# States scanned one step later, between the two scans of alpha, and x of five pairs stored by halves

**Profile.** One profiled execution on the slowest core, in us unless ns is written; L12 is line 12 of the kernel. 1 busy time (PEld: TensorE's weight loads), 2 busy tenths in 40 slices (PEclk: granted clock), 3 DMA queues, 4 the chain that ended last, 5 costly groups with the idle time before them and its releaser, 6 DMA issues.

```text
span 535.3 us, 11805 instructions
## 1 busy us (share of the span) xinstructions
PE 521.7 (97%) x4142; PEld 513.7 (96%) x4142; DVE 442.9 (83%) x800; ACT 287.7 (54%) x607; POOL 73.0 (14%) x65
## 2 busy tenths in 40 slices
PE   7999898999999999999999999999999999999997
PEld 7888888899999999999999999999999999999997
DVE  8999997898897667776686878899898889889875
ACT  4888887666534343343443643546455554545353
POOL 5888886000000000000000000000000000000000
PEclk9999999999999999999999999999999999999999
DMA  8799886276311110302044011202020211201011
GB/s 324 283 345 346 301 297 217 80 239 216 114 59 60 31 59 11 118 15 69 15 148 148 1 45 45 89 2 90 0 88 1 87 43 45 73 15 47 0 45 44
DMA packets 37163, 56.93 MB, mean 106 GB/s; under 512 B 3328, under 2 KB 27392, under 8 KB 37120
## 3 DMA queue, kind: packets, MB, share of 16 engines
q1 hardware_dynamic: 34000, 51.65, 28.9%
q10 hardware_dynamic: 3120, 4.72, 2.5%
HBM read 42.20 MB, written 14.16 MB: 105 GB/s over the span
## 4 chain that ended last, share of the span: by engine, by line
PE 93%; issue 2%; SPq 2%; DMA 1%; DVE 1%; ACT 0%; POOL 0%; ACTq 0%; DVEq 0%
PE y_bank L1447 26%; PE y_bank L1506 19%; PE theta_bank L1493 9%; PE x_bank L1493 9%; PE y_bank L1477 7%; PE theta_bank L1434 6%; PE weighed L1348 5%; PE x_sum L1308 4%; PE x_sum L1323 2%; PE turned L1335 2%; SPq L718 1%; PE x_bank L1422 1%; PE turned L1353 1%; PE x_sum L1294 1%; DMA a_in<-in_a_rows 1%
## 5 line engine op out<-in xcount | busy, mean ns | idle before, releaser
L1506 PE MATMUL y_bank<-first_w,z 128*128 128x384 f32 x576 | 109.6, 335 | 0.0
L1506 PEld LDWEIGHTS y_bank<-first_w,z 128*128 128x128 f32 x576 | 101.2, 188 | 0.0
L1447 PE MATMUL y_bank<-first_w,z 128*128 128x384 f32 x432 | 78.0, 337 | 0.1
L1447 PE MATMUL y_bank<-rest_w,z 128*128 128x384 f32 x432 | 76.9, 336 | 0.0
L1447 PEld LDWEIGHTS y_bank<-first_w,z 128*128 128x128 f32 x432 | 74.5, 188 | 0.3 <-issue 0.3
L1447 PEld LDWEIGHTS y_bank<-rest_w,z 128*128 128x128 f32 x432 | 74.7, 188 | 0.0
L1023 ACT ACTIVATE out_rows<-theta_bank 128x386 f32<-128x386 f32 x32 | 15.8, 494 | 50.9 <-PE theta_bank L1493 50.9
L1253 DVE TENSOR_SCALAR x_rows<-out_rows,taps 128x384 f32<-128x384 f32 x64 | 26.9, 420 | 19.5 <-ACT out_rows L1023 19.4
L1434 PE MATMUL theta_bank<-theta_w,x_t 128*128 128x384 f32 x216 | 41.6, 336 | 0.2 <-DVE x_t L1144 0.2
L1256 DVE SCALAR_TENSOR_TENSOR x_rows<-out_rows,taps,x_rows 128x384 f32<-128x384 f32 x64 | 39.6, 619 | 2.3
L1260 DVE SCALAR_TENSOR_TENSOR z_full<-out_rows,taps,x_rows 128x384 f32<-128x384 f32 x64 | 39.6, 619 | 2.3
(11 more groups left out here) (126 smaller groups left out, 973.2 us busy)
## 6 DMA issues: line engine op xcount, KB each, us to landing
a_in<-in_a_rows SPq DMA_DIRECT2D x15, 390.0 KB, 5.7
k_in<-in_k_rows SPq DMA_DIRECT2D x15, 384.0 KB, 5.3
q_in<-in_q_rows SPq DMA_DIRECT2D x14, 384.0 KB, 5.2
v_in<-in_v_tokens SPq DMA_DIRECT2D x16, 288.0 KB, 4.6
x_in<-x_scratch SPq DMA_DIRECT2D x24, 192.0 KB, 2.5
y<-x_all SPq DMA_DIRECT2D x7, 576.0 KB, 3.3
u_scratch<-u_sum ACTq DMA_DIRECT2D x6, 576.0 KB, 3.5
u_first<-u_scratch SPq DMA_DIRECT2D x4, 577.5 KB, 4.4
```

The costliest lines, as they stand in the source:

```text
L1447: ins = pe.matmul(y_bank[2 * d + half][:, 0:HALF], z[s % 2][part][zp][:, d * P:(d + 1) * P], mixing_w(part, wp, s)[:, half_tokens(half)], ...
L1506: ins = pe.matmul(out_bank[half][t][:, 0:MODEL], g[k % 4][gp][:, t * P:(t + 1) * P], out_w[wp][f], start=f == 0 and i == 0, stop=f == FF_T ...
```

**Starting point.**

| what | before |
|---|---|
| time, median of 3 | 536.63 us (536.6 to 539.88) |
| the profiled execution | 536.98 us, span 535.3 us |
| granted TensorE clock | 1.00 |
| PE busy | 521.7 us (97%) |
| DVE busy | 442.9 us (83%) |
| ACT busy | 287.7 us (54%) |
| POOL busy | 73.0 us (14%) |
| mean DMA rate | 106 GB/s |

**Computes.**

```python
for t in range(S):
    state = alpha[:, :, t, :, None] * state + np.einsum('bhd,bhe->bhde', k[:, :, t], v[:, :, t])
    y[:, :, t] = np.einsum('bhd,bhde->bhe', q[:, :, t], state)
...
# second layer, x = y as (4, 768, 384)
theta = x @ w_theta
zr, zi = x * cos(theta), x * sin(theta)
u = x + w_tok_r @ zr + w_tok_i @ zi
u = u + relu(u @ w_ch)
# third layer, d_ff = 1024
h = relu(u @ w_in);  gate = sigmoid(conv3(h));  out = (h * gate) @ w_out
```

**Change tried.** Five things are done. `scan_state` runs for o in place of p, right behind `scan_after`, with a third buffer for `state_decay`. `inside(o, 1)` moves behind the mask. `judge` and `place` move ahead of it, and `added` of that step waits until the sum is read. In `score`, the three turned keys that share a bank with `added_state` move to the end, behind the wait for the states. And x of pairs 0 to 4 is stored one half a step in steps 3 to 12, not one pair a step in steps 2 to 6; x of pairs 2, 3 and 4 is kept in places that pairs 10, 11 and 12 use later.

```diff
+STORED_FROM = 3
...
     def pair_step(i):
         p, o = i - 1, i - 2
         do.scan_after(i)
+        if o >= 0:
+            do.scan_state(o)
         do.scale_k(i)
         do.spread(i)
...
         if o >= 0:
             do.inside(o, 0)
-            do.inside(o, 1)
         if p >= 0:
             do.mask(p)
             do.mask_late(p)
             do.select(p)
+        if i == JUDGED_AT:
+            do.judge()
+            do.place()
+        if o >= 0:
+            do.inside(o, 1)
+        if p >= 0:
             do.added(p)
-            if i == JUDGED_AT:
-                do.judge()
-            do.scan_state(p)
-            if i == JUDGED_AT:
-                do.place()
...
-        if o >= 0:
+        for n in range(KEPT_LATE[0]):
+            for half in range(2):
+                if i == STORED_FROM + 2 * n + half:
+                    do.store_half(n, half)
+        if o > KEPT_LATE[-1]:
             do.store(o)
 
     def pair_tail():
         p, o = PAIRS - 1, PAIRS - 2
+        do.scan_state(o)
...
-        state_decay, state = (ring(x, 2, [P, HEAD_DIM, CHUNKS], on=part) for x in ("state_decay", "state"))
+        state_decay = ring("state_decay", 3, [P, HEAD_DIM, CHUNKS], on=part)
+        state = ring("state", 2, [P, HEAD_DIM, CHUNKS], on=part)
...
     def rows_of_x(o):
+
+        if 2 <= o < KEPT_LATE[0]:
+            return x_late[o - KEPT_LATE[0]]
...
+        def store_half(o, half):
+            x_copied.done(sp, 2 * o + half)
+            store_rows(o, x_stored[o % 2].sem, (half,))
...
         def keep(o, half):
             x_made.done(act, 2 * o + half)
-            if half == 0 and o not in KEPT_LATE:
+            if half == 0 and o > KEPT_LATE[-1]:
                 x_stored[o % 2].done(act, stored_ahead(o))
+
+            if half == 0 and o in KEPT_LATE[-3:]:
+                x_stored[o % 2].done(act, (o - KEPT_LATE[-3] + 2) // 2)
...
         def spread(i):
             after_done.done(act, i)
-            stated.done(act, i - 2)
-            act.activation(state_decay[i % 2][:, :, 0:ENTERED],
+            stated.done(act, i - 3)
+            act.activation(state_decay[i % 3][:, :, 0:ENTERED],
...
             spread_done.done(dve, i - 2)
+            capped.done(dve, i - 2)
...
         def added(p):
             if p == 0:
                 fill("keys")
             k_copied.done(pe, p)
+            if p == JUDGED_AT - 1:
+                pe.wait_ge(judged, 1)
...
         def judge():
             measured.done(pe, PAIRS - 1)
             capped.done(pe, PAIRS - 1)
+            k_copied.done(pe, JUDGED_AT - 1)
...
             weigh(1, 1)
-            stated.done(pe, p - 1)
-            for c in range(3):
-                keys(0, c)
-                keys(1, c)
+            keys(0, 0)
+            keys(0, 1)
+            weigh(1, 2)
+            keys(0, 2)
             keys(0, 3)
-            weigh(1, 2)
+            weigh(1, 3)
             keys(0, 4).then_inc(turned_first.sem, 1)
-            weigh(1, 3)
             weighed_first.done(pe, p)
             masked.done(pe, p - 1)
...
             weigh(0, 2)
             keys(1, 3)
+            keys(1, 4)
             weigh(0, 3).then_inc(scored.sem, 1)
-            keys(1, 4).then_inc(k_back.sem, 1)
+
+            stated.done(pe, p - 1)
+            keys(1, 0)
+            keys(1, 1)
+            keys(1, 2).then_inc(k_back.sem, 1)
```

More of the change, by code:

```diff
@@ L221 @@
 PLACES = """refill_piece score scan_after scale_k spread cap by_token inside scan_before scale_q mask mask_late select added
-scan_state high bring keep low theta_high theta_low compare waves refill judge place divert decide store store_late halve hold turn lower theta angle sines
+scan_state high bring keep low theta_high theta_low compare waves refill judge place divert decide store store_half store_late halve hold turn lower theta angle sines
 product round_z fill load load_first load_weight spare prepare mix sums end send join front gate split back_ff fetch""".split()
@@ L583, in layer @@
     theta_got, theta_high_done, theta_low_done = (signal("att_theta_" + x) for x in ("got", "high", "low"))
-    N_CONST, N_DVE_CONST = 7, 6
+    N_CONST, N_DVE_CONST = 7, 7
     def piece_loaded(n):
@@ L710, in decide, with store_rows @@
             to_batch[LAST] = sp.value_load(batch_of[LAST][0:1, 0:1], min_val=LAST, max_val=BATCH)
-        def store_rows(o, sem):
+        def store_rows(o, sem, halves=range(2)):
             b, first_head = o // PAIRS_PER_BATCH, 2 * (o % PAIRS_PER_BATCH)
             assert not to_batch or b in to_batch
-            for half in range(2):
+            for half in halves:
                 for g in range(2):
@@ L721, in store @@
         def store(o):
-            if o not in KEPT_LATE:
-                x_copied.done(sp, 2 * o + 1)
-                store_rows(o, x_stored[o % 2].sem)
+            x_copied.done(sp, 2 * o + 1)
+            store_rows(o, x_stored[o % 2].sem)
+        def store_half(o, half):
+            x_copied.done(sp, 2 * o + half)
+            store_rows(o, x_stored[o % 2].sem, (half,))
         def store_late(s):
@@ L816, in _ @@
         sp.sem_inc(c_got[0].sem, 16)
-        program(sp, Work(refill_piece=refill_piece, refill=refill, decide=decide, store=store, store_late=store_late, load_first=load_first,
+        program(sp, Work(refill_piece=refill_piece, refill=refill, decide=decide, store=store, store_half=store_half, store_late=store_late, load_first=load_first,
                          load=load, load_weight=load_weight, spare=spare, prepare=prepare, end=store_u, back_ff=back_ff))
@@ L1133, in scan_state @@
             dve.tensor_tensor_scan(state[p % 2][:, :, :].rearrange("p e c -> p (e c)"), added_state,
-                                   state_decay[p % 2][:, :, :].rearrange("p e c -> p (e c)"),
+                                   state_decay[p % 3][:, :, :].rearrange("p e c -> p (e c)"),
                                    0.0, ALU.add, ALU.mult).then_inc(stated.sem, 1)
@@ L1276, in _ @@
         dve.memset(resets_words[:, :], 0.0).then_inc(dve_const, 1)
-        for u in range(2):
+        for u in range(3):
             dve.memset(state_decay[u][:, :, ENTERED:], 0.0).then_inc(dve_const, 1)
```

**Effect.** New time over old: 0.9915, so faster.

The changed kernel took 532.82 us (median of 6, 532.05 to 533.39) where the kernel before took 536.96 us (median of 6, 536.6 to 539.88): a ratio of 0.9915, with a 95% interval of 0.9901 to 0.9928. Timed once more beside other runs, it gave 0.9892 (0.9877 to 0.9908). The gain is 4 to 6 us.

A forecast was written before the change was run, and what follows sets the result against it. VectorE was taken to set the pace of the pair steps, with TensorE just under it. Savings of 2.6 + 0.3 = 2.9 us gave 536.6 - 2.9 = 533.7 us, between 532.0 and 536.4, with chance 0.86 for within 1%.

The forecast's parts named there:

- The states scan would no longer wait for TensorE's products: VectorE's pair steps: scanned a step later, the states find their products ready, so seven waits go, saving 2.6 us.
- A wait costs its idle time: VectorE's pair steps: the seven waits for products were counted at their 2.6 us of waiting, with nothing added.
- A step without a wait stays 4.97 us long: VectorE's pair steps: a step with no wait takes 4.97 us; no saving from shorter steps was counted.
- The range test gives back 0.3 us: VectorE's wait for the range test's sum: asked for earlier, but that step's products wait for it; 0.3 of 0.6 us saved.
- The sum: Savings in the pair stage: 2.6 us for the products plus 0.3 us for the range test, 2.9 us.
- passes on as predicted: Behind the pair stage: TensorE is nearly always busy, so the 2.9 us saved there reaches the kernel's end.
- TensorE needs 4.83 us a step and barely allows it: Pair steps: TensorE without waits needs 4.83 us, just under VectorE's 4.97, so the saving is barely allowed.
- The stores by halves count zero: Stores of x by halves: worth 0 us, since none of the waits named is for a transfer.
- The strongest way to the other side: Pair steps: late GpSimd q or last-turned keys cost 0.3 us in 14 steps, 4.2 us lost; about 538 us.

**Why the prediction came near, and where its sum was short.**

The main cause of the gain is that VectorE, which sets the pace of the pair steps, no longer stands still or starts late there. The largest part is that the scan over the states no longer waits for TensorE: it did so seven times, 2.6 us in all and 3.2 us with the overlap that a wait loses. The next is that VectorE's steps without a wait went from 4.97 to 4.83 us. About 2 us of the gain would be lost if x were still stored whole ahead of the loads: with the old stores put back the time was 535.1 us. The last pair's second scan of alpha starts 5.17 us earlier (84.79 to 79.62 us), and the profiled span is 5.0 us shorter; the medians differ by 4.1 us (536.96 to 532.82), in a second timing by 5.7 (537.81 to 532.1). The prediction counted 2.9 us. That 533.7 us lies so near the 532.82 measured is in part luck: against 5.0 us in the profile and 5.7 in the second timing its sum is little more than half.

**The states scan would no longer wait for TensorE's products: right.** It waited 2.6 us in seven waits in the steps before the change, and in none after it.

**A wait costs its idle time: a little too small.** Where VectorE does not wait, the next operation starts 0.09 us before the last has ended. Seven waits so cost 2.6 + 7 x 0.09 = 3.2 us. With the waits gone and the steps made 5.01 us long by one added wait, the last second scan of alpha still started 3.27 us earlier than before the change. That fits: 3.2 us for these waits and 0.7 for that of the range test, which was gone in this run as well, less 0.04 us in each of 14 steps.

**A step without a wait stays 4.97 us long: wrong, and the largest miss of the sum.** This was the term that it lacked. It fell to 4.83 us with the same operations in it. Before, the second scan of alpha had to wait for the reciprocal, and started 0.22 us behind the reciprocal's start; now the states scan stands between them, which needs nothing of the reciprocal and starts 0.11 us behind it. 13 steps of 0.13 us are 1.7 us. With one wait added that makes the states scan stand behind the reciprocal's end, the step went to 5.01 us, the span of the profiled execution from 530.3 to 532.1 us and the time from 532.8 to 534.15 us. With the states put behind the second scan of alpha, which then follows the reciprocal directly again, the steps without a wait took 4.96 us, as before the change. The prediction had put the states scan into its new place in the list, and asked only what it waited for there, not what had waited in that place before. The Trainium skill, in VectorE: DVE Perf Modes, section "The DRAIN you can't avoid", reports copies that took as long with a semaphore behind each as with one behind the last, and says of it that "the semaphore costs nothing extra here". This case differs, and the measurement decides: one semaphore wait between two operations of VectorE, a reciprocal and a scan, moved the start of the second by 0.18 us in each step. The same section adds that a next operation that is not held starts earlier, and without the wait the trace agrees: the scan starts 0.11 us behind the start of a reciprocal of 0.20 us.

**The range test gives back 0.3 us: half of that.** Its wait went from 0.58 to 0.44 us, so 0.14.

**The sum.** 3.2 + 1.7 + 0.1 = 5.0 us, against 5.17 measured at that scan and 2.9 predicted. In the tail, the stretch behind the last pair step, TensorE, now busy without a gap, takes some of it back, as the start of the first transposes of x behind the last `bring` shows. Before:

```profile
93.27 0.55 PE L1422 MATMUL x_bank<-ident,x_in 128*128 128x128 f32 x3
```

After:

```profile
88.63 0.55 PE L1449 MATMUL x_bank<-ident,x_in 128*128 128x128 f32 x3
```

That is 4.64 us. Where TensorE next waits for rows of x from memory, the shift is 4.94 us (117.58 to 112.64), and at the end 5.0. So it passes on as predicted: TensorE is busy 60.00 of 60 us from 180 to 240 us in both.

**TensorE needs 4.83 us a step and barely allows it: right in what follows from it, with the number a little too large.** After the change it is busy all 10.00 us from 60 to 70 us, where it was 9.19, and there its steps take 4.75 us from start to start (`inside` at 60.48 and at 65.23), while it catches up after a wait; VectorE's take 4.83. So VectorE still sets the pace, with TensorE 0.08 us a step behind it as the next limit.

**The stores by halves count zero: right alone, wrong in this company.** Put into the kernel before by themselves, they gave 537.12 us against 537.46 (ratio 0.9990, 0.9970 to 1.0009). Taken out of the changed kernel, they cost about 2 us: 535.1 us, ratio 0.9954 (0.9930 to 0.9978) against 0.9915 (0.9901 to 0.9928). The four transfers of one pair hold the sync engine's queue for 1.85 to 3 us ahead of the load of q, and the loads beside them take longer to land: the median for q from 20 to 60 us was 5.7 us where it was 4.9 in the changed kernel, for k 6.4 where it was 5.1. In steps of 5.2 us that hardly showed (one wait of 0.5 us for a load in the steps); in steps of 4.83 us k and q come late, and GpSimd, TensorE and VectorE wait one behind the other. With whole stores placed behind the load of q, and a step later, the time was 532.71 us, as good as that of the changed kernel, though q took no less time to land (6.1 us): it was issued earlier. The prediction had read the waits of the kernel before, which say what limits it at its own pace. The Trainium skill, in Perfetto Trace Analysis, section "What 'DMA-bound' means", names as a limit, beside the DMA engines themselves, the issuing engine's sequencer when its track is solid with DMA slices. With the stores whole at their old place the sync engine's is, from 19.99 to 28.33 us, but for gaps of at most 0.1 us, and the two placings of the same stores, 535.1 and 532.71 us, agree with it.

**The strongest way to the other side, that GpSimd's q or the keys turned last would come late: real, but not at this place.** After the change TensorE waits at the start of its scores 1.2 us in three times, before it 6.4 us in eleven. With the states put behind the second scan of alpha, 1.8 us later, the keys turned last waited for them, 3.5 us in eight waits, and the time was 538.12 us: all of the gain gone.

What stays open: how the 5.17 us divide exactly, since no run took the waits away alone; the kernel with the added wait for the reciprocal comes nearest, and gained 0.73% (0.9927, 0.9901 to 0.9953). Nor did a run try the move of `inside`, the order of the turned keys or the earlier range test each by itself. Also open is why the load of q comes later in some executions of the changed kernel than in others: GpSimd waited for it 0.5 us in one profiled execution and 2.3 us in the other, and the executions spread from 530.7 to 534.2 us.

**What to carry to other kernels.**

Measure a step on the engine that sets the pace from start to start. Where an operation needs the result of the one just ahead of it on the same engine, put an independent one between them: it fills the time in which the dependent one could not start. Here that was worth 0.13 us a step.

When a loop gets shorter, look again at every load whose slack was only just enough, and at what stands ahead of it in its queue; put loads that an engine will soon want ahead of stores that nobody waits for.

An operation moved to a new place must be checked from both sides: what it waits for there, and who waits for it. One place further down cost the whole gain here.

**What the runs showed of the hardware.**

- Two VectorE operations without a dependency overlap in the profile by about 0.09 us (mask 64.78 to 65.45, next operation at 65.36). With a wait on the operation just ahead, the next starts 0.02 to 0.09 us behind its end (reciprocal 57.37 to 57.57, scan at 57.59; with the added wait, reciprocal 59.86 to 60.06, scan at 60.15). Why one is 0.02 and the other 0.09 us, no run shows.
- Four transfers of 72 KB held the sync engine's queue for 1.85 to 3.01 us, while the loads of 384 KB took 0.43 us there each as a rule (up to 1.62).
- Beside whole stores the same loads took longer from issue to landing, wherever the stores stood in the queue: median for q from 20 to 60 us 5.7 and 6.1 us, against 4.9 in the changed kernel. This holds in the shorter steps; in the kernel before, also with whole stores, it was 4.8.
